# Routed experts and a dense network on one core: the last eight weight pieces parted in another stage, token indices summed per row of a tile, the second expert's tokens turned through three banks

### Which function is being tuned?

```python
def _attn_ref(q, k, v):                      # (4, 12, 448, 64) each
    scale = 1.0 / np.sqrt(q.shape[-1])
    scores = scale * np.matmul(q, k.transpose(0, 1, 3, 2)) - np.log(S)
    return np.matmul(1.0 / (1.0 + np.exp(-scores)), v)

def _moe_ref(x, w_gate, w1, w2):             # N, D, E, F = 1792, 768, 8, 1024
    cap = N // E
    logits = x @ w_gate
    for idx in np.argsort(-logits.flatten()):
        tok, e = int(idx) // E, int(idx) % E
        if assigned[tok] >= 0 or counts[e] >= cap:
            continue
        assigned[tok] = e
        counts[e] += 1
    for e in range(E):
        mask = assigned == e
        out[mask] = np.maximum(x[mask] @ w1[e], 0.0) @ w2[e]

def _moe2_ref(x, w_in, w_out, alpha):        # d_model, d_ff = 768, 2048
    h = x @ w_in
    g = np.maximum(h, 0.0) + alpha * np.minimum(h, 0.0)
    return g @ w_out
```

### What was edited?

- The eight pieces after attention are no longer parted there: their rounding on ScalarE, their subtraction on GpSimd and their stores are removed. In the first group, these eight units are loaded unparted, rounded on ScalarE and subtracted on VectorE six units ahead, as an expert's weights are, and then stored to `ffn_parts` for the other three groups. A ring slot used by such a unit comes free when that store is done.
- The one-hot matrix is 112 wide and not 224; a slot's half is carried by zeroing the token parts of the other half, so that one matmul with six columns takes the place of two with three. Five small VectorE instructions are added to each round.
- The second expert's tokens are turned by twelve transposes into three PSUM banks, copied and subtracted bank by bank, and not by six pieces through one area, each waiting for the one before.
- The passes of the third and fourth rounds start one and two units earlier: six in place of four of the third round stand ahead of the first unit of w_in. Some gathers are put in another order, and each tile's scatter waits for its own rows only.

```diff
-        slot_row = sb("slot_row", [P, CAP], BF16)
+        slot_row = sb("slot_row", [P, P], BF16)
...
+        in_tile = [sb(f"in_tile{i}", [P, G]) for i in range(2)]
+        slot_in = sb("slot_in", [P, G])
+        tile_parts = sb("tile_parts", [P, G, 2, 3], BF16)
...
-        slot_hot = stage[:].bitcast(BF16).rearrange("p (g s) -> p g s", g=G)
+        slot_hot = stage[:, 0:G * P // 2].bitcast(BF16).rearrange("p (g s) -> p g s", g=G)
...
-        SEL_BANK = EC // 2
+        SEL_BANK = [EC // 2, 0]
...
-        PRE0, PRE_AHEAD, PRE_ALL = PRE_RING, PRE_RING - 2, 2 * FC
-        assert PRE_RING == PAIRS and PAIRS % 2 == 0 and PAIRS * B < PRE_ALL
+        PRE0, PRE_AHEAD, PRE_ALL = PRE_RING, PRE_RING - 2, PAIRS * B
+        assert PRE_RING == PAIRS and PAIRS % 2 == 0 and PRE_ALL < 2 * FC
...
+        def is_late(u):
+            return 2 * OWN <= u < STEPS and ffn_piece(u) >= PRE_ALL
+
+
+        SPLIT = [u for u in range(LAST) if is_own(u) and u >= OWN or is_late(u)]
+        LATE = [u for u in range(STEPS) if is_late(u)]
+        assert len({u % UNIT_RING for u in LATE}) == len(LATE) and LATE[0] + UNIT_RING >= STEPS
+
         def splits(u):
-
-            return 2 * OWN * (u // STEPS) + min(u % STEPS, 2 * OWN) - OWN
+            return sum(other < u for other in SPLIT)
...
-                SEL_AT[r] = [OWN] * PIECES
+                SEL_AT[r] = []
             else:
                 if r == 2:
-                    passes, later = (22, 23, 24, 25, 29, 30, 31, 32), (34, 35, 37, 41)
+                    passes, later = (21, 22, 23, 24, 25, 26, 29, 30), (32, 33, 35, 39)
                 elif r == 3:
-                    passes, later = range(45, 53), (54, 55, 57, STEPS + 4)
+                    passes, later = range(43, 51), (53, 54, 56, STEPS + 4)
...
                 sp.wait_ge(*stored(piece))
             for duo in range(GROUPS):
                 for u in range(STEPS * duo + 2 * OWN, STEPS * duo + STEPS):
-                    if u >= UNIT_RING:
-                        sp.wait_ge(unit_used, u - UNIT_RING + 1)
-                    sp.dma_start(unit[:, u % UNIT_RING, :, 0:D].bitcast(F32), ffn_parts[ffn_piece(u)]).then_inc(loaded(u)[0], 16)
+                    slot, piece = u % UNIT_RING, ffn_piece(u)
+                    sp.wait_ge(unit_used, u - UNIT_RING + 1)
+                    if is_late(u):
+                        to = raw[:, slot, LOW, 0:D]
+                        if piece % 2 == 0:
+                            sp.dma_start(to.rearrange("p (c f) -> p c f", c=DC),
+                                         w_in.rearrange("(c p) (m f) -> p c m f", p=128, f=128)[:, :, piece // 2]
+                                         ).then_inc(loaded(u)[0], 16)
+                        else:
+                            sp.dma_start(to, w_out.rearrange("(m p) n -> p m n", p=128)[:, piece // 2]
+                                         ).then_inc(loaded(u)[0], 16)
+                    else:
+                        if piece >= PRE_ALL:
+                            sp.wait_ge(late_stored[piece - PRE_ALL], 16)
+                        sp.dma_start(unit[:, slot, :, 0:D].bitcast(F32), ffn_parts[piece]).then_inc(loaded(u)[0], 16)
+                if duo == 0:
+                    for u in LATE:
+                        sp.wait_ge(w_split, splits(u + 1))
+                        sp.dma_start(ffn_parts[ffn_piece(u)], unit[:, u % UNIT_RING, :, 0:D].bitcast(F32)
+                                     ).then_inc(late_stored[ffn_piece(u) - PRE_ALL], 16)
...
-            for piece in range(PAIRS * B, PRE_ALL):
-                slot = piece % PRE_RING
-                pool.wait_ge(pre_rounded, piece + 1)
-                pool.tensor_tensor(pre_parts[:, slot, LOW], pre_raw[:, slot], pre_parts[:, slot, HIGH].bitcast(F32),
-                                   ALU.subtract).then_inc(pre_split, 1)
-                pool.wait_ge(pre_split, PRE0 + piece + 1)
-                pool.dma_start(ffn_parts[piece], pre_parts[:, slot].bitcast(F32)).then_inc(pre_stored[slot], 16)
-
...
+            def free_slot(u):
+                if u >= UNIT_RING:
+                    wait(unit_used, u - UNIT_RING + 1)
+                    if is_late(u - UNIT_RING):
+                        wait(late_stored[ffn_piece(u - UNIT_RING) - PRE_ALL], 16)
...
-                        wait(unit_used, u - UNIT_RING + 1)
+                    free_slot(u)
...
-                    wait(rows_taken, ROWS * q + 2 * TILES * (i + 1))
                     for t in range(TILES):
+                        wait(rows_taken, ROWS * q + 2 * (TILES * i + t + 1))
...
+                    early = max(0, IDX_AT[2 * q + 3] - STEPS * q - (STEPS + DC - UNIT_RING))
+                    gather_w2(2 * q + 2, range(early))
                     gather_x(2 * q + 3)
                     if q < GROUPS - 2:
                         repeat_suit(2 * q + 4)
-                    gather_w2(2 * q + 2)
+                    gather_w2(2 * q + 2, range(early, EC))
...
-            def turn_first():
-
-                pe.wait_ge(x_gathered, 16 * TILES)
+            def turn_first(r):
+
+                pe.wait_ge(x_gathered, 16 * TILES * (r + 1))
...
-                            last = pe.transpose(psum[:, SEL_BANK + i, at:at + P],
+                            last = pe.transpose(psum[:, SEL_BANK[r] + i, at:at + P],
...
                 routed[0] = ROUND_STEPS * r + IDX_READ
                 for half in range(2):
                     pe.wait_ge(hot_done, 2 * r + half + 1)
-                    for t in range(TILES):
-                        for g in range(G // 2 * half, G // 2 * half + G // 2):
-                            last = pe.matmul(rt_idx[:, 3 * t:3 * t + 3], slot_hot[:, g, t * P:(t + 1) * P],
-                                             token_parts[:, g, :], start=(t == 0 and g == 0),
-                                             stop=(t == TILES - 1 and g == G - 1), skip_group_check=True)
+                    for g in range(G // 2 * half, G // 2 * half + G // 2):
+                        last = pe.matmul(rt_idx, slot_hot[:, g, :], tile_parts[:, g].rearrange("p t i -> p (t i)"),
+                                         start=(g == 0), stop=(g == G - 1))
                 last.then_inc(idx_summed, 1)
...
+                if s == OWN:
+                    turn_first(1)
...
-                        pe.wait_ge(sel_split, PIECES * r)
+                        if r == 1:
+                            pe.wait_ge(first_split, DC // 2)
+                        else:
+                            pe.wait_ge(sel_split, PIECES * (r - 1))
...
+            def wait_parts(u):
+                if is_late(u):
+                    pe.wait_ge(w_split, splits(u + 1))
+                else:
+                    pe.wait_ge(*loaded(u))
...
-                pe.wait_ge(*loaded(u))
+                wait_parts(u)
...
-            def round_pre(b, j, first, load=True):
-
-                slot = j % PRE_RING
-                act.wait_ge(pre_loaded[slot], 16 * (b + j // PRE_RING + 1))
+            def round_pre(b, j, first, last):
+
+                act.wait_ge(pre_loaded[j], 16 * (b + 1))
                 if not first:
-                    act.wait_ge(pre_stored[slot], 16 * (b + j // PRE_RING))
-                act.copy(pre_parts[:, slot, HIGH], pre_raw[:, slot]).then_inc(pre_rounded, 1)
-                if load:
+                    act.wait_ge(pre_stored[j], 16 * b)
+                act.copy(pre_parts[:, j, HIGH], pre_raw[:, j]).then_inc(pre_rounded, 1)
+                if not last or j + PRE_AHEAD < PAIRS:
                     act.wait_ge(pre_split, PRE0 + PAIRS * b + j + PRE_AHEAD - PRE_RING + 1)
                     load_pre(b, j + PRE_AHEAD)
...
-                    if is_own(u):
+                    if u in SPLIT:
                         act.wait_ge(*loaded(u))
                         act.copy(unit[:, u % UNIT_RING, HIGH, 0:width(u)], raw[:, u % UNIT_RING, LOW, 0:width(u)]
...
-            for j in range(PRE_ALL - PAIRS * B):
-                round_pre(B, j, False, load=(PAIRS * B + j + PRE_AHEAD < PRE_ALL))
             widen(1)
...
+                if s == OWN:
+                    for i in range(DC // 2):
+                        act.wait_ge(first_turned, DC // 2 + i + 1)
+                        act.copy(x_high[1][:, 2 * i:2 * i + 2, :].rearrange("p c s -> p (c s)"),
+                                 psum[:, SEL_BANK[1] + i, 0:2 * CAP]).then_inc(first_taken, 1)
...
-                    if is_own(u):
+                    if u in SPLIT:
                         dve.wait_ge(w_rounded, splits(u + 1))
                         dve.tensor_tensor(unit[:, u % UNIT_RING, LOW, 0:width(u)], raw[:, u % UNIT_RING, LOW, 0:width(u)],
                                           unit[:, u % UNIT_RING, HIGH, 0:width(u)].bitcast(F32), ALU.subtract
...
+                    if s0 == OWN:
+                        for i in range(DC // 2):
+                            dve.wait_ge(first_taken, DC // 2 + i + 1)
```

(57 more changed lines are left out.)

### Where does the old version spend its time?

The page is one execution under the profiler, slowest core; times in us unless marked ns, Lnnn a source line. Parts: engine busy times, 40 slices in busy tenths (PEclk is TensorE's granted clock), DMA queues, the critical chain, the costliest instruction groups (busy, mean ns, idle before and its releaser), DMA issues.

```text
span 1101.1 us, 16745 instructions
## 1 busy us (share of the span) xinstructions
PE 989.4 (90%) x6464; PEld 868.6 (79%) x6464; DVE 592.5 (54%) x1407; ACT 392.0 (36%) x631; POOL 201.8 (18%) x218
## 2 busy tenths in 40 slices
PE   5999999703959999998999999999999999999993
PEld 3656666403949889988988999999899999989993
DVE  3344444497847753972876296387719647221110
ACT  4666767411024212144512223561222256222212
POOL 0001010163241010113401003441000335100001
PEclk9999999955979999998999999999999999999997
DMA  9799996574359767516696864669686445976501
GB/s 209 220 255 253 269 266 212 196 292 124 137 169 280 278 219 241 176 51 188 200 364 203 247 217 128 169 195 356 225 245 217 150 125 182 343 252 213 189 1 50
DMA packets 122627, 228.61 MB, mean 208 GB/s; under 512 B 51552, under 2 KB 69344, under 8 KB 122560
## 3 DMA queue, kind: packets, MB, share of 16 engines
q1 hardware_dynamic: 84352, 117.19, 33.8%
q0 software_dynamic: 22432, 97.88, 28.2%
q10 hardware_dynamic: 15776, 12.62, 4.0%
HBM read 191.14 MB, written 36.52 MB: 207 GB/s over the span
## 4 chain that ended last, share of the span: by engine, by line
PE 83%; DVE 8%; DMA 3%; ACT 3%; issue 2%; POOL 1%; ACTq 0%; SPq 0%; DVEq 0%; POOLq 0%
PE psum L805 20%; PE psum L817 19%; PE psum L758 10%; PE psum L788 9%; PE psum L585 7%; PE psum L570 6%; DVE hits L1263 3%; PE psum L753 2%; PE psum L554 2%; PE psum L783 1%; PE psum L602 1%; PE psum L683 1%; PE psum L595 1%; DMA raw<-in_moe_w_dram,w_idx 1%; PE psum L698 1%
## 5 line engine op out<-in xcount | busy, mean ns | idle before, releaser
L805 PE MATMUL psum<-y_high,unit 128*128 128x448 f32 x768 | 232.0, 370 | 5.8 <-ACT below L952 4.3
L817 PE MATMUL psum<-g_high,unit 128*128 128x448 f32 x768 | 230.7, 368 | 2.8 <-DVE g_low L1194 2.8
L805 PEld LDWEIGHTS psum<-y_high,unit 128*128 128x128 f32 x768 | 145.1, 189 | 19.4 <-ACT below L952 5.8
L817 PEld LDWEIGHTS psum<-g_high,unit 128*128 128x128 f32 x768 | 144.3, 188 | 16.3 <-DVE g_low L1194 5.1
L805 PE MATMUL psum<-y_low,unit 128*128 128x448 f32 x384 | 140.9, 367 | 0.0
L817 PE MATMUL psum<-g_low,unit 128*128 128x448 f32 x384 | 140.3, 365 | 0.0
L1166 DVE TENSOR_TENSOR unit<-raw,unit 128x768 fp32r<-128x768 f32 (+1 forms) x98 | 102.2, 1070 | 48.1 <-ACT unit L925 41.9
L951 ACT ACTIVATE above<-psum 128x448 f32<-128x448 f32 x64 | 34.9, 545 | 257.0 <-PE psum L805 257.0
L1189 DVE SCALAR_TENSOR_TENSOR below<-below,neg_alpha,above 128x448 f32<-128x448 f32 x64 | 43.8, 685 | 148.8 <-ACT below L952 146.6
L758 PE MATMUL psum<-x_high,unit 128*128 128x224 f32 x672 | 121.0, 281 | 2.7 <-DVE unit L1166 2.7
L788 PE MATMUL psum<-h_high,unit 128*128 128x224 f32 x672 | 115.5, 276 | 2.3 <-issue 2.3
(11 more groups left out here) (152 smaller groups left out, 1358.1 us busy)
## 6 DMA issues: line engine op xcount, KB each, us to landing
unit<-ffn_parts SPq DMA_DIRECT2D x128, 768.0 KB, 5.5
ffn_parts<-pre_parts POOLq DMA_DIRECT2D x32, 768.0 KB, 4.2
pre_raw<-in_moe_w_in_dram ACTq DMA_DIRECT2D x16, 384.0 KB, 4.1
pre_raw<-in_moe_w_out_dram ACTq DMA_DIRECT2D x16, 384.0 KB, 3.6
q_in<-in_q_dram SPq DMA_DIRECT2D x24, 224.0 KB, 4.9
k_in<-in_k_dram SPq DMA_DIRECT2D x24, 224.0 KB, 5.3
v_in<-in_v_dram SPq DMA_DIRECT2D x24, 224.0 KB, 5.0
x_rows<-x_tok POOLq DMA_DIRECT2D x8, 672.0 KB, 6.1
```

Of the source, the lines that this page charges most:

```text
L805: last = pe.matmul(psum[:, IN_BANK, 0:PAIR], w, y[:, c, :], start=(c == 0 and i == 0), stop=(c == DC - 1 and i == 2))
L817: last = pe.matmul(psum[:, OUT_BANK + d, 0:PAIR], w, g[:, m % 2, :], start=(m == 0 and i == 0), stop=(m == FC - 1 and i == 2))
```

### What were the times without the change?

| What | Value |
|---|---|
| time, median of 3 runs | 1101.73 us |
| the profiled execution: time, span | 1102.86 us, 1101.1 us |
| TensorE busy | 989.4 us (90%) |
| VectorE busy | 592.5 us (54%) |
| ScalarE busy | 392.0 us (36%) |
| GpSimd busy | 201.8 us (18%) |
| mean granted clock of TensorE | 0.953 |
| 215 to 275 us: TensorE busy, VectorE busy | 13.0 us, 48.9 us, of 60 |
| 315 to 335 us: TensorE busy, granted clock | 8.21 us of 20, 0.57 |
| sum of indices on TensorE (line 683, 32 matmuls), first expert | 3.13 us, from 262.18 |
| the same, second expert | 1.61 us, from 311.20 |
| passes of the third round (line 1263), first four | from 352.20 to 365.27 us |
| waits of TensorE after 345 us, largest three | 4.9, 4.3, 2.9 us in total |

### What was predicted before the run?

Up to 275 us TensorE waits for VectorE's first round, so delayed passes there move the end. Terms -10.8 - 0.8 - 5.6 - 5.5 + 5.5 + 2 = -15.2 us from 1101.7 give 1087 us, between 1081 and 1094.

### Did it help?

New time over old: 0.9868, so faster.

The changed kernel takes 1088.04 us (median of 4 runs, 1087.04 to 1089.46), the kernel before 1102.56 us (1101.02 to 1104.69). The ratio is 0.9868, with a 95% interval of 0.9847 to 0.9889: 14.5 us less.

What follows compares the result with a forecast made beforehand.

Steps and rivals of the forecast that it cites:

- The first round: First five VectorE passes, 218.19 to 244.93 us: long `trial` instructions wait for GpSimd's eight subtractions; removing them gains 10.8 us.
- The index sum: Index sum halves: about 0.8 us gained before the first expert, 5.6 us of TensorE together in the seven other rounds.
- The three banks: Second expert, first transpose of its tokens to first matmul: 10.85 us become 5.3 us, so 5.5 us gained.
- The six passes ahead of `y_low`: Third round: two more passes of 3.18 us ahead of `y_low` make TensorE wait, about 5.5 us lost.
- The late subtractions: First group: eight VectorE subtractions of about 1 us beside the fourth round's passes cost 2 us of waits.

### Why was the prediction right, and where two errors cancelled?

The time was foretold at 1087 us and measured at 1088.0 us, with 1102.6 us before. The main cause is that VectorE no longer waits for GpSimd in the first round. Around it, one loss was taken at less than half its size, and one gain was not seen; that the two nearly cancel is luck.

- **The first round, 10.8 us foretold.** It held, with 10.4 us measured. From the first pass to the threshold the kernel before takes 36.1 us and the changed one 25.7 us. (The forecast counted five steps of 3.18 us; the first takes 3.62 us in either kernel.) The kernel before with only GpSimd's eight subtractions left out, and all loads, roundings and stores kept, takes the same 25.7 us there and 1094.0 us in all (ratio 0.9903). VectorE's `trial`, one column wide, lasts 0.16 us alone and 2.27 us beside GpSimd's subtraction, and the two end together. With a memset of the same size in place of the subtraction, nothing is delayed: the two-input instructions that lie beside a memset keep their 0.16 to 0.19 us. This is how the Trainium skill has it (SBUF - State Buffer, "Who interferes with whom"): a VectorE instruction with two SBUF inputs contends with a GpSimd instruction that reads SBUF, not with one that only writes it. The runs agree, with 25.7 us beside the memset and 36.1 us beside the subtraction.
- **The index sum, 6.4 us foretold.** A sum at a granted clock of 1.00 fell from 1.61 to 0.78 us. With the sum of before put back alone, the changed kernel takes 1093.8 us, 5.7 us more (4.7 us if each is compared with the kernel before on its own chip). Right, but ahead of the first expert it gave 0.3 us, not 0.8.
- **The three banks, 5.5 us foretold.** From the first transpose to the first matmul 10.85 us became 5.42 us. But only part of it lasted: with the six pieces put back, the changed kernel takes 1090.7 us, 2.7 us more, within the spread of the runs, and VectorE's first pass starts 1.9 us later. TensorE came earlier to weights that did not come earlier: before the change GpSimd issued the first gather of the second expert's w2 5.6 us ahead of that expert's first matmul, after it 0.1 us ahead. With the six pieces back, TensorE no longer waits ahead of w2.
- **The six passes ahead of `y_low`, 5.5 us of loss foretold.** This term was mis-sized. From the second expert's first matmul to the end of the first unit of w_in the kernel takes 12.75 us more (51.98 us, 39.23 us before). Three parts add up to it. The two more passes of 3.18 us cost 6.35 us; the forecast took 0.9 us off, but TensorE already waited 0.9 us for `y_low` before the change, so nothing could be taken off. The first pass starts 25.16 us after the second expert's first matmul, not 21.41 us, 3.75 us more (with the six pieces put back it is 21.97 us): the gathers of that expert's w2 stand on GpSimd behind a wait of 4.4 us for a store, and ScalarE and VectorE, both in order, hold h back until they land. And in the standstill ahead of `y_low` TensorE's granted clock falls to 0.50 (1.2 GHz), so the first unit of w_in takes 6.63 us and not 3.98, 2.65 us more. The forecast had neither the late start nor the clock. With four passes as before the kernel takes 1081.2 us, 6.8 us less. Six of the eight gathers moved ahead of that wait give nothing (1087.6 us): VectorE still waits for the last one, its first pass starts at 339.3 us and not at 339.1, and the wait for `y_low` grows from 4.5 to 10.3 us.
- **The late subtractions, 2 us of loss foretold.** They cost some 3 to 4 us: TensorE waits 4.3 us for VectorE in that stretch, 0.4 us before the change, and 1.1 us where the subtractions are left out, a kernel that takes 1084.0 us.
- **What the forecast didn't see.** The change also issues two gathers of the third expert's weights ahead of the fourth expert's tokens. In the kernel before, TensorE stood still for 4.9 us between the first and the second group, and its next unit took 4.5 us for 2.7. With that order undone the wait is back, at 5.2 us, and the kernel takes 1092.2 us, 4.2 us more (2.8 us by the same comparison; the intervals overlap, the wait is clear). The forecast had read this wait in the list of waits and asked of no line of the diff whether it touched it.

So the sum was right by two errors. The stretch with the six passes lost 12.75 us where 5.5 were foretold, 7.2 us too little loss. The stretch from the end of the first w_in unit to the fourth expert's w1 gained 7.7 us where the terms foretold (two index sums, 1.7 us, against the 2 us of late subtractions) come to a loss of 0.3 us, 8.0 us too little gain. Of that gain, 4.9 us are the wait between the groups, 1.9 us its slow unit, 2.2 us a wait for the flags that is gone and 1.7 us the index sums, against 3.9 us more of waits for `g_low`; that comes to 6.8 us, and 0.9 us stay unexplained.

Two versions beat both kernels. With the third round's table of before alone it is 1081.2 us (ratio 0.9800, 0.9780 to 0.9820). With the repeating of the logits cut in two as well, so that four gathers fill GpSimd's wait for its store, it is 1078.4 us (0.9796, 0.9772 to 0.9820). The second shortens the stretch from the second expert's first matmul to the first unit of w_in by 4.8 us more in the profiles; how much of that the time keeps stays open.

### What carries over to other kernels?

Look for VectorE instructions that are far longer than their size asks, and lay GpSimd's timeline beside them: such a wait is in the busy time, in no list of waits. Before crediting a faster step, ask which next input is ready by the new time; if it is a load issued in order behind a wait, move the load as well, and then look again at what stands behind it. Where filler work of an in-order engine stands ahead of something that is waited for, count how much of it fits from the time at which the engine really starts it.

### What did the runs show of the hardware that was not expected?

Most of GpSimd's indirect gathers that run beside VectorE's subtractions with two inputs in SBUF are longer than the others. The timeline of GpSimd in the changed kernel, where VectorE subtracts six units from 312.55 to 319.45 us and then nothing until 326.41 us:

```profile
313.78 2.02 POOL L518 DMA_INDIRECT raw<-in_moe_w_dram,w_idx  x1 [0.30 <-issue]
316.11 1.92 POOL L518 DMA_INDIRECT raw<-in_moe_w_dram,w_idx  x1 [0.31 <-issue]
318.33 1.94 POOL L518 DMA_INDIRECT raw<-in_moe_w_dram,w_idx  x1 [0.30 <-issue]
320.57 0.95 POOL L518 DMA_INDIRECT raw<-in_moe_w_dram,w_idx  x1 [0.30 <-issue]
```

Three of 1.9 to 2.0 us lie beside the subtractions, the rest takes 0.95 us. With six gathers put first, one issued at 322.28 us beside such subtractions took 4.32 us. But not every one is delayed: with four passes ahead of w_in one took 1.03 us beside them (at 316.37 us), and with the repeating cut in two another 1.01 us (at 319.49 us). No run separates the two engines there, so the link is read from the times alone. The Trainium skill (SBUF - State Buffer, "Who interferes with whom") infers that such an instruction does not hold up descriptor generation. These rows speak against it only if the time is lost there; a gather also reads its indices from SBUF, and no run parts the two.

The other is how long transfers take around the broadcast load of the logits (896 KB). The six such loads of the changed kernel take 12.0 to 15.9 us to land. In the run with one pass ahead of h the load took 11.7 us, with 100 GB/s moving in its first 4.6 us and 176 GB/s in the rest, so its length isn't the price of a full set of DMA engines. The gathers issued right behind it are late too: 9.6 to 11.8 us behind the first load of the changed kernel, 8.5 to 12.8 us behind the third, where gathers of weights take 4.6 us in the median. While the last one ahead of the first pass was under way (10.3 us), 371 GB/s moved; in the kernel before one took 11.95 us with 176 GB/s moving. Whether the load in front or the other traffic delays them, no run separates.
